# A masked attention in three score passes or in two: bit rows carried beside the high parts, moved rows, and another order of work

## The edit

Scores take two passes of fp32r instead of one of bf16 and two of fp32r. The first contracts QA with KA: the high part of q against the high part of k in rows 0 to 63, and in rows 64 and up the bucket bits of each query and key with their weights. The second contracts QB with KB: the high and low parts of q against the low and high parts of k. ScalarE copies the transposed q and k into QB and KB alone; SyncE moves the high rows by DMA to QA and KA. Four projection matmuls of 384 columns, twice a head, put the sign sums of q and k into rows 64 to 127 of PRB; VectorE writes them as weighted bits into QA, with two columns of constants that GpSimd makes at the start, and a DMA moves the rows of k to KA. The subtraction of the low part comes a step later and in two halves of 384 columns, and the transposes of each half wait for their half alone. Scores now come first in a step of TensorE, and the exponential before the copy of the transposes on ScalarE. Preparing the next head falls on steps 0 to 4. The logits are added by GpSimd, the shift is made by a tensor_scalar, and the third copy of k's low part (K3) goes. Each helper's new form is below.

```diff
-        QS = [take_fr(S) for _ in range(2)]
-        kx0 = at_fr[0]
-        KS = [take_fr(S) for _ in range(2)]
-        KX = [take_fr(S) for _ in range(2)]
+        QA, KA, QB, KB = ([take_fr(S) for _ in range(2)] for _ in range(4))
         PTL = [take_fr(NQ, GW) for _ in range(2)]
         VS = [take_fr(NQ, P) for _ in range(2)]
         Q2 = [take_fr(NQ, 2, D) for _ in range(2)]
-        K3 = [take_fr(NQ, 3, D) for _ in range(2)]
+        K2 = [take_fr(NQ, 2, D) for _ in range(2)]
...
+            def move_rows(h, u):
+                need(sp, prepped, 4 * h + 3)
+                sp.dma_start(QA[u][0:D, :].bitcast(f32), QB[u][0:D, :].bitcast(f32)).then_inc(qk_ready[u], 16)
+                need(sp, prepped, 4 * h + 4)
+                sp.dma_start(KA[u][0:D, :].bitcast(f32), KB[u][D:P, :].bitcast(f32)).then_inc(qk_ready[u], 16)
+                for n in range(2):
+                    need(sp, bits_done, 2 * h + n + 1)
+                    sp.dma_start(KA[u][D:D + 32, n * HALF:(n + 1) * HALF].bitcast(f32),
+                                 QA[u][D + 32:P, n * HALF:(n + 1) * HALF].bitcast(f32)).then_inc(qk_ready[u], 16)
+            move_rows(0, 0)
             for u in range(2):
                 head(u, u)
+                move_rows(u + 1, 1 - u)
             with sp.Fori(1, NH // 2 - 1) as hp:
                 for u in range(2):
                     head(2 * hp + u, u)
+                    move_rows(2 * hp + u + 1, 1 - u)
+            move_rows(NH - 1, 1)
...
-                    hi = dst[u][:, :, 0, :] if raw is qraw else dst[u][:, :, 1, :]
+                    need(pool, prep_ps, 3 * (h - 2) + (2 if raw is qraw else 3))
+                    hi, lo = (dst[u][:, :, n, :] for n in ((0, 1) if raw is qraw else (1, 0)))
                     pool.tensor_tensor(hi, raw[u], one.unsqueeze(2).to_broadcast([P, NQ, D]), ALU.mult).then_inc(qk_hi, 1)
                     pool.wait_ge(qk_hi, n + 1)
-                    if raw is qraw:
-                        ins = pool.tensor_tensor(dst[u][:, :, 1, :], raw[u], hi.bitcast(f32), ALU.subtract)
-                    else:
-                        ins = pool.tensor_tensor(dst[u][:, :, 0:3:2, :], raw[u].unsqueeze(2).to_broadcast([P, NQ, 2, D]),
-                                                 hi.bitcast(f32).unsqueeze(2).to_broadcast([P, NQ, 2, D]), ALU.subtract)
-                    ins.then_inc(qk_split, 1)
+                    pool.tensor_tensor(lo, raw[u], hi.bitcast(f32), ALU.subtract).then_inc(qk_split, 1)
...
+            marks = 0
+            for to, bounds in ((worth, ((114, 1.0), (96, 0.0), (82, 2 * MISS), (76, -MISS), (70, -MISS))),
+                               (above, ((102, -1.0), (96, 0.0), (76, -1.0), (70, 0.0)))):
+                pool.memset(to, 0.0).then_inc(bit_rows, 1)
+                marks += 1
+                for p, value in bounds:
+                    pool.wait_ge(bit_rows, marks)
+                    pool.affine_select(out=to, in_=to, compare_op=ALU.is_ge, fill=value, base=-p,
+                                       pattern=[[0, 1]], channel_multiplier=1).then_inc(bit_rows, 1)
+                    marks += 1
+            pool.wait_ge(bit_rows, marks)
...
+                need(pool, lg_add, 2 * h + g)
+                if isinstance(h, int):
+                    b = h // H
+                    lg = LG[:, b * NQ + g * GT:b * NQ + (g + 1) * GT, :]
+                else:
+                    lg = LG[:, ds(((h >> 3) & (B - 1)) * NQ + g * GT, GT), :]
+                pool.tensor_tensor(lg, lg, XF[g][:, :, D:FW], ALU.add).then_inc(lg_add, 1)
...
+            def copy_qk(h, u, n):
+                act.wait_ge(prep_ps, 3 * h + n + 1)
+                for src, dst, scale in (((PRB[:, 0:512], QB[u][:, 0:512], SCALE),),
+                                        ((PRB[:, 0:256], QB[u][:, 512:768], SCALE), (PRB[:, 256:512], KB[u][:, 0:256], 1.0)),
+                                        ((PRB[:, 0:512], KB[u][:, 256:768], 1.0),))[n]:
+                    act.activation(dst, src, ACT.Copy, scale=scale).then_inc(prepped, 1)
...
             def step(h, u, t):
                 tau = NQ * h + t
-                rho, group, _ = prep_of(h, u, t)
-                if within(rho, 0, TAU_END):
-                    prep_copy(rho, group)
-                if within(tau - 2, 0, TAU_END):
-                    _, _, tl = lagged(h, u, t)
-                    g, c = tl // GT, tl % GT
-                    act.wait_ge(probs_t, tau - 1)
-                    if c == 0:
-                        need(act, heads_t, 2 * h + g - 1 if t >= 2 else 2 * h - 2 + g - 1)
-                    act.activation(PTH[g][:, :, c * P:(c + 1) * P].rearrange("p (b j) q -> p b j q", b=2),
-                                   PTP[:, :, 0:GW].rearrange("p b (j q) -> p b j q", j=3), ACT.Copy).then_inc(pt_hi, 1)
                 if within(tau - 1, 0, TAU_END):
                     ue, te = (u, t - 1) if t else (1 - u, NQ - 1)
@@ -623,14 +624,25 @@
                     need(act, probs_t, tau - 2)
                     act.activation(PR[te % 2].rearrange("p (b k) -> p b k", b=2), SP[te % 2][:, :, 0:HALF], ACT.Exp, bias=nbs[:, c:c + 1],
                                    scale=scl[:, c:c + 1], accum_out=rsum[:, c:c + 1]).then_inc(probs, 1)
+                if within(tau - 2, 0, TAU_END):
+                    _, _, tl = lagged(h, u, t, 2)
+                    g, c = tl // GT, tl % GT
+                    act.wait_ge(probs_t, tau - 1)
+                    if c == 0:
+                        need(act, heads_t, 2 * h + g - 1 if t >= 2 else 2 * h - 2 + g - 1)
+                    act.activation(PTH[g][:, :, c * P:(c + 1) * P].rearrange("p (b j) q -> p b j q", b=2),
+                                   PTP[:, :, 0:GW].rearrange("p b (j q) -> p b j q", j=3), ACT.Copy).then_inc(pt_hi, 1)
                 n, hv, _, _, third = pv_of(h, u, t)
                 if third == GT - 1 and within(hv, 0, NH):
                     act.wait_ge(heads_t, n + 1)
                     need(act, fin, n)
                     act.activation(OTS, OT[:, 0:GW], ACT.Copy).then_inc(heads_ts, 1)
-            for rho in range(NQ + 1):
-                prep_copy(rho, (rho // NQ, rho // NQ, rho % NQ))
+                if t < 3 and within(h + 1, 0, NH):
+                    copy_qk(h + 1, 1 - u, t)
...
-            def bits_of(group, side):
-                bu, r = group
-                o = (r % 3) * 256
-                rows, dst, op, by = (32, qbits[bu], ALU.mult, 2 * MISS) if r < 3 else (64, kbits[bu], ALU.subtract, 0.5)
-                dve.tensor_scalar(dst[0:rows, o:o + 256].rearrange("p (b c) -> p b c", b=2), SP[side][0:rows, :, HALF:512],
-                                  0.0, by, ALU.is_gt, op).then_inc(bits_done, 1)
+            def bits_of(h, u, n):
+                dve.wait_ge(z_ps, 2 * h + n + 1)
+                dve.tensor_scalar(QA[u][D:P, n * HALF:(n + 1) * HALF], PRB[D:P, 0:HALF], above[D:P, :], worth[D:P, :],
+                                  ALU.is_gt, ALU.mult).then_inc(bits_done, 1)
             def step(h, u, t):
                 tau = NQ * h + t
-                rho, group, bits = prep_of(h, u, t)
-                if within(rho, 0, TAU_END + 1):
-                    dve.wait_ge(z_ps, rho)
-                    bits_of(bits, t % 2)
                 if within(tau - 1, 0, TAU_END):
                     c = (u * NQ + t - 1) if t else (1 - u) * NQ + NQ - 1
                     dve.wait_ge(maxed, tau)
                     dve.tensor_scalar(scl[:, c:c + 1], nmx[:, c:c + 1], MISS / 2, None, ALU.is_lt)
-                    dve.scalar_tensor_tensor(out=nbs[:, c:c + 1], in0=nmx[:, c:c + 1], scalar=MISS / 2, in1=nmx[:, c:c + 1],
-                                             op0=ALU.is_lt, op1=ALU.mult).then_inc(shifts, 1)
+                    dve.tensor_scalar(nbs[:, c:c + 1], nmx[:, c:c + 1], MISS / 2, nmx[:, c:c + 1], ALU.is_lt, ALU.mult).then_inc(shifts, 1)
+                if within(tau - 3, 0, TAU_END):
+                    _, _, tl = lagged(h, u, t, 3)
+                    g, c = tl // GT, tl % GT
+                    dve.wait_ge(pt_hi, tau - 2)
+                    for b in range(2):
+                        dve.tensor_tensor(PTL[g][:, 3 * b:3 * b + 3, c * P:(c + 1) * P], PTP[:, b, 0:GW].rearrange("p (j q) -> p j q", j=3),
+                                          PTH[g][:, 3 * b:3 * b + 3, c * P:(c + 1) * P].bitcast(f32), ALU.subtract).then_inc(pt_lo, 1)
                 if t in (2, 5) and within(h - 1, 0, NH):
                     g = t // 3
@@ -820,35 +830,20 @@
                     dve.wait_ge(fin, n + 1)
                     need(dve, x_st[g], 16 * (h - 1))
+                    need(dve, lg_add, n - 1)
                     o = OT[:, 0:GT * FW].rearrange("p (t c) -> p t c", t=GT)
                     rec = rrec[:, g * GT:(g + 1) * GT].unsqueeze(2)
                     dve.tensor_tensor(XF[g], o, rec.to_broadcast([P, GT, FW]), ALU.mult).then_inc(x_out, 1)
-                    if isinstance(h, int):
-                        b = (h - 1) // H
```

(195 more changed lines are left out.)

33 lines of the change are left out of this document (6 added, 27 removed).

## What the kernel has to compute

```python
q_bits = einsum('bhsd,dk->bhsk', q, proj) > 0        # B=2, H=8, S=768, D=64, 6 bits
k_bits = einsum('bhsd,dk->bhsk', k, proj) > 0
mask = q_bucket[:, :, :, None] == k_bucket[:, :, None, :]
scores = where(mask, D ** -0.5 * (q @ k.T), -1e9)
attn = exp(scores - max(scores)); attn /= sum(attn)
x = attn @ v                                          # then moe, then moe2
```

## Where the time went without the edit

| | before |
|---|---|
| median of 3 runs | 870.22 us (868.49 to 870.31) |
| the profiled execution | 868.82 us, its span 867.2 us |
| PE / DVE / ACT / POOL busy, share of the span | 94% / 62% / 50% / 20% |
| PE busy in 100 to 150, 150 to 200, 200 to 250, 250 to 300 us | 48.86, 49.23, 48.86, 49.24 us |
| granted TensorE clock in these stretches | 1.00 |
| DVE / ACT / POOL busy in 200 to 250 us | 40.49 / 33.44 / 18.52 us |
| ACT: exponential L624, its accumulator read, copy of transposes L616 (mean of one) | 990, 197, 812 ns |
| ACT: copies of q and k L598, L601, copy of the output L630 | 383, 602, 489 ns |
| DVE: subtraction L839, maximum L846, bits L794, shifts L809 and L808 | 955, 954, 406, 369 and 135 ns |
| DVE: output L825, logits L833 | 407, 208 ns |
| chain of waits, share of the span | PE 82%, DVE 8%, issue 4%, ACT 3% |

### One profiled run, no edit

How to read it: one execution, slowest core, us unless ns; L and a number is a source line. 1 busy time by engine, 2 the same in 40 slices (tenths; PEclk the granted TensorE clock), 3 DMA queues, 4 the chain that set the end, 5 groups by cost and what they waited for, 6 DMA issues and landing times.

```text
span 867.2 us, 14496 instructions
## 1 busy us (share of the span) xinstructions
PE 814.7 (94%) x5062; PEld 728.9 (84%) x5062; DVE 535.9 (62%) x1020; ACT 433.0 (50%) x752; POOL 174.5 (20%) x181
## 2 busy tenths in 40 slices
PE   6899999999999999589999999699999999999995
PEld 5799999999999997478999999688888888888883
DVE  4688878878888878676777776343346343453312
ACT  2576676667667666245555555333334233333210
POOL 5453333444443314360000000000001000010001
PEclk9999999999999999779999999899999999999998
DMA  4202111111111201185656566332333332343001
GB/s 141 87 11 64 37 36 36 39 38 36 36 36 36 67 10 39 46 294 178 196 196 195 194 195 195 100 104 91 98 102 125 114 99 96 98 145 99 1 1 48
DMA packets 62197, 81.51 MB, mean 94 GB/s; under 512 B 5824, under 2 KB 46784, under 8 KB 62144
## 3 DMA queue, kind: packets, MB, share of 16 engines
q1 hardware_dynamic: 58688, 71.38, 25.9%
q0 software_dynamic: 3456, 9.44, 3.3%
HBM read 74.52 MB, written 6.29 MB: 93 GB/s over the span
## 4 chain that ended last, share of the span: by engine, by line
PE 82%; DVE 8%; issue 4%; ACT 3%; DVEq 1%; POOL 0%; DMA 0%; POOLq 0%; SPq 0%; ACTq 0%
PE PTP L1181 32%; PE SP L1181 11%; PE SP L1137 8%; PE PTP L1094 7%; PE SP L1077 6%; PE SP L1201 6%; PE OT L1122 5%; PE SP L1202 3%; PE OT L1107 2%; PE PRB L1066 2%; DVE AR L846 2%; DVE AR L809 2%; DVE FR L839 1%; ACT AR L624 1%; ACT FR L643 1%
## 5 line engine op out<-in xcount | busy, mean ns | idle before, releaser
L1181 PE MATMUL PTP<-FR 128*128 128x512 f32 (+1 forms) x1632 | 302.2, 338 | 10.9 <-DVE FR L865 10.9
L865 DVE TENSOR_TENSOR FR<-AR,FR 128x1024 fp32r<-128x1024 f32 (+3 forms) x195 | 180.5, 950 | 187.0 <-ACT FR L643 155.5
L1181 PEld LDWEIGHTS PTP<-FR 128*128 128x128 f32 x1632 | 256.2, 192 | 46.9 <-issue 10.5
L643 ACT ACTIVATE FR<-AR 128x1024 fp32r<-128x1024 f32 x114 | 118.1, 1051 | 1.8 <-DVE AR L833 1.8
L616 ACT ACTIVATE FR<-PTP 128x768 fp32r<-128x768 f32 x96 | 78.0, 812 | 75.8 <-PE PTP L1094 75.8
L839 DVE TENSOR_TENSOR FR<-PTP,FR 128x768 fp32r<-128x768 f32 x96 | 91.7, 955 | 36.7 <-ACT FR L616 36.7
L588 POOL DMA_INDIRECT out_dram<-AR x12 | 11.8, 985 | 465.3 <-DVE AR L1024 463.5
L1181 PE MATMUL SP<-FR 128*128 128x512 f32 x432 | 103.6, 389 | 0.0
L1137 PE MATMUL SP<-FR 128*128 128x384 f32 x384 | 97.7, 376 | 0.0
L624 ACT ACTIVATE AR<-SP,AR 128x768 f32<-128x768 f32 x96 | 95.1, 990 | 4.2 <-DVE AR L809 4.0
L1181 PEld LDWEIGHTS SP<-FR 128*128 128x128 f32 x432 | 81.1, 188 | 16.8
(11 more groups left out here) (103 smaller groups left out, 872.2 us busy)
## 6 DMA issues: line engine op xcount, KB each, us to landing
AR<-in_moe_w_dram SPq DMA_DIRECT2D x64, 512.0 KB, 3.6
AR<-in_moe_w_a_dram SPq DMA_DIRECT2D x18, 512.0 KB, 3.5
AR<-in_moe_w_b_dram SPq DMA_DIRECT2D x18, 512.0 KB, 3.6
AR<-in_moe_w_out_dram SPq DMA_DIRECT2D x18, 512.0 KB, 4.5
AR<-in_q_dram SPq DMA_DIRECT2D x16, 192.0 KB, 2.7
AR<-in_k_dram SPq DMA_DIRECT2D x16, 192.0 KB, 2.8
AR<-in_v_dram SPq DMA_DIRECT2D x16, 192.0 KB, 2.4
x_rows<-AR POOLq DMA_DIRECT2D x32, 96.0 KB, 2.2
```

What stands on the lines that cost most here:

```text
L643: act.activation(ring(c)[0], RAW[c % NRAW], ACT.Copy).then_inc(chunk_hi, 1)
L865: return dve.tensor_tensor(out, a, b, op)
L1181: ins = pe.matmul(ps, l, r, start=first and m == 0, stop=last and m == 2)
```

## Measured

New time over old: 0.9519, so faster.

The changed kernel takes 827.23 us, the median of 4 runs (826.76 to 828.87), beside 869.36 us for the kernel before on the same chip: a ratio of 0.9519, 95% interval 0.9499 to 0.9538. The profiled execution took 827.44 us, with a span of 825.8 us.

The account below looks back on a forecast made before the run. The prediction took TensorE to bound the attention: 870 us less 53 of saved work, plus 8 for moved-row waits and 8 for a later start, gave 833, and 830 us with a few waits gone; range 808 to 848 us.

Parts of the forecast that it names:

- TensorE bounds the attention: Attention, ending near 350 us: TensorE is the limit, busy about 49 us in every 50 from 100 to 300 us.
- a few waits: TensorE in the attention: a few of its waits should go too, taking the forecast from 833 to 830 us.
- The saved work: TensorE in the attention: score, projection and transpose work falls by 3.3 us a head, 53 us in sixteen heads.
- the bf16 pair of matmuls: Scores on TensorE: dropping the bf16 bit pass saves 0.25 us a step, 1.5 us a head.
- The projections: TensorE, each head: 24 short projections costing 3.0 us become eight of 384 columns costing 1.6, saving 1.4 us.
- The shift instruction: VectorE in the attention: it loses most of a slow shift instruction, counted among its reduced work; no separate size given.
- The halves: VectorE's subtraction: halves add an overhead but shorten the round in which transposes wait for it; no size given.
- A wait for the moved rows in every head, 8 us,: Each head: last bit rows, made one step before use, need over 2 us to land; 0.5 us a head.
- The late start, 8 us,: Kernel start: row moves queue behind 2 MB of weights, so the first scores come some 8 us later.
- put at 2.3 us a step: VectorE in the attention: needs about 2.3 us, within a step of about 2.85 us.
- uneven steps: Attention: VectorE and ScalarE are near enough to TensorE that uneven steps cost a little; no size given.
- ScalarE was put at 2.5: ScalarE in the attention: needs about 2.5 us, within a step of about 2.85 us.

## Review

### Why the prediction was right, and where its reason was not

**The main cause.** The time fell by 42 us because two limits that coincided at about 3.2 to 3.4 us a step were lifted together: TensorE's work, about 3.9 us a head less, and a loop between TensorE and ScalarE that no longer runs in the new order. Neither alone gives it. With one score pass (0.36 us a step by the starts, 35 us in all) taken from the kernel before in its old order the time went from 869.0 only to 867.8 us, and with 47 us of TensorE's work taken out, three quarters of what the change takes, to 858.5 us; with TensorE's old score and projection work put back into the changed kernel it rose from 827.2 to 862.1 us, its attention still 17 us shorter than before. What share belongs to which part has no single answer, as they don't add up, and no run changes the order on ScalarE alone, so which part of the new order undoes the loop is read from the program and not shown.

**"TensorE bounds the attention" was the step that failed.** It was read from 49 busy microseconds in every 50, and the timeline bears that out (some 0.65 us of gaps in a head of 20.6 us). It is true and doesn't suffice: a second limit of the same length stood behind it. In each step TensorE waited for an exponential, projected and transposed; ScalarE then copied the transposes and, behind them in its order, made the next exponential. That is 3.2 us in most steps, with the scores and the values outside of it, and in the trace of before its last instruction ended at 216.76 us where TensorE went on at 216.81 us. By the forecast's way of adding, the score pass taken from the old kernel should have given its 35 us; it gave 1. The change makes the exponential ahead of the copy of the transposes on ScalarE, and puts scores, not the transposes, behind the wait on TensorE; from 100 to 300 us TensorE's matmuls no longer wait for an exponential at all. The forecast credited this with "a few waits" only.

**The saved work** was forecast at 3.3 us a head, 53 us, and the attention became 50.3 us shorter, 3.1 us a head. That the two are close is luck. By the distances between starts TensorE lost 3.9 us a head, 62 us: the bf16 pair of matmuls was put at 0.25 us a step and costs 0.34 (scores 1.04 us with it, 0.70 without), since the forecast priced the four that stay by a group of the values product, 0.79 us, and they take 0.70. The projections saved 1.4 us and the transposes 0.4, as forecast. Against this, the forecast let the time follow TensorE's work in full, and the new order leaves TensorE about 1.5 us of gaps in a head of 17.5 us where the old one left 0.65: once a head a stretch of the chain runs through ScalarE's copy and then the maximum, the bits, the subtraction and the scaled output on VectorE (194.1 to 199.7 us in one head) before TensorE goes on. With 3.4 us a head of matmuls put back, only 2.1 came onto the time.

**The shift instruction** was counted as a little less work for VectorE. It is worth more, since it was stalled in the path from the maximum to the exponential: with the old form put back alone, the changed kernel took 838.7 us, 11.4 us more; in the kernel before with one score pass left out, the new form alone gave 7.7 us.

**The halves** of the subtraction were said to shorten the round in which transposes wait for it. They do, by little: with it in one piece the kernel took 836.6 us, 9.3 us more, of which 7.6 us lie in the attention and 1.7 us in a later start that the edit doesn't touch.

**A wait for the moved rows in every head, 8 us,** was wrong: from 100 to 300 us TensorE waits for no DMA. In one head the bits are written by 197.54 us, a move of bit rows lands in 1.9 us, and the scores that need them start at 200.60 us, behind all of the last step.

**The late start, 8 us,** was right in cause, and 9.9 us in size. The first scores start at 27.28 instead of 17.39 us, because the moves of the first head's rows stand behind 2 MB of weights in SyncE's queue. With the moves issued ahead of the loads they start at 19.52 us, and the kernel took 819.2 us, 8.0 us less. The Trainium skill, DMA: Bandwidth & Descriptors, "Two DMAs through the same engine are not ordered", says that descriptors in one queue of a DMA engine start in order; the trace agrees, with 7.26 us for the last move behind the weights and 2.02 us ahead of them.

**VectorE** was put at 2.3 us a step, with a note that uneven steps would cost a little, and takes 2.6 (44.11 us busy in 50, at 2.92 us a step): two halves of the subtraction take 1.02 us together where one took 0.955, and the bits 0.69 us twice a head. ScalarE was put at 2.5 and takes 2.2 us. So the number came out near (830 against 827.2 us) while its terms were off both ways: the work taken from TensorE 9 us too small and the gaps that open in its place left out, 3 us too much for both together; 3 us of waits taken off on top; 8 us added for a wait that isn't there; and the start 2 us too small. The range held; the reason held only in part.

### What to carry to other kernels

A TensorE that is busy 98% of the time is one limit, not the only one, and a recorded 97% can hide gaps of 1.5 us in 17.5, which the distances between starts show. So before matmuls are taken out, follow one step around the loop through every engine's program order (here transposes, copy, exponential, next transposes) and add it up; if it is as long as the work, only a change of both pays. Take the price of a group from its own kind and place: 0.79 and 0.70 us for four matmuls of one width are 9 us apart over 96 steps of scores. Change the order on all engines together: with the scores moved to the end of TensorE's step and all else of the new order kept, the kernel took 1037 us. An instruction off TensorE that takes 0.14 us most of the time and up to 0.9 us twice a head is worth a look, and so is the first transfer that queues behind bulk loads.

### What the hardware showed that was not expected

A scalar_tensor_tensor on VectorE with one element to a partition, both inputs in SBUF, took 0.14 us alone and mostly 0.54 to 0.97 us when GpSimd ran a tensor_tensor on SBUF: in one case it began 0.11 us after GpSimd's instruction and ended with it (200.39 and 200.38 us). From 30 to 350 us that holds for all 31 long cases of the kernel before and all 31 of the changed kernel with the old form: each ended within 0.03 us of such an instruction. A tensor_scalar with one SBUF tensor input and a pointer took 0.20 us at the same place. The Trainium skill, SBUF — State Buffer, "Who interferes with whom", says that a DVE instruction with two SBUF inputs contends with a GpSimd instruction that reads SBUF and one with a single SBUF input does not, outside the 2-port modes; the traces agree in both halves, and the price in this kernel was 11.4 us.

With the scores at the end of TensorE's step TensorE was busy 35 to 36 us in 50, and from 100 to 300 us its granted clock was 0.86 to 0.90, a mean over stretches at 2.4 and at 1.2 GHz; in all other kernels of this study, busy 45 us or more in 50, it stayed at 0.99 to 1.00 in 100 to 300 us.
